# First four tiles: r and k turned by TensorE out of the tokens' rows, and outputs made in x's layout

## The edit

In the first four tiles the transposed copy of r and k is no longer loaded. TensorE turns them out of the tokens' rows by matmuls against the identity into PSUM, in tiles of 64 columns for even heads (so that rows 48 to 63 are written too), and VectorE scales them out of PSUM into the tiles where the loads went. GpSimd's product r*u, which overwrites r, now waits for the turn. The outputs are made with v as the stationary operand, in blocks of 32 features, straight in the layout of x; a block that lies across two heads takes the odd head's half from a copy of v padded with zeros (`early_mixed`) and the even head's half by a second matmul. The copy of the outputs and their transposes are gone. Besides: the loads of w go first and on two queues; there are 19 warming matmuls instead of 37; the lower-half diagonals of tiles 2 and 3 are GpSimd's; the updates of tiles 1 to 3 stand behind the first `hidden` of the block; the half tables are written by ScalarE instead of GpSimd; the attention for the second block starts one step later; and `outputs` of the slots has fewer waits.

```diff
-WARM_FIRST = 6
-WARM, WARM_WAIT, WARM_FIRST_OUTPUT = 26, 3, 5
+WARM_FIRST, WARM, WARM_WAITS = 6, 8, (3, 1, 2, 3, 1, 1)
...
-            return ((5, 6), (0, 1), (2, 3), (4, 7))[j] if early(i) else (7, 6) if isinstance(i, int) and i == J else (7, HB0 + j % 2)
+            return ((5, 6), (0, 1), (4, 7), (2, 3))[j] if early(i) else (7, 6) if isinstance(i, int) and i == J else (7, HB0 + j % 2)
...
+        def early_bank(j):
+            return (5, 1, 4, 2)[j]
+        def turned_banks(j):
+            return 2 if j else 0
...
+            sp.wait_ge(init_dve, 1)
+            sp.dma_start(w_col[HB:HB + D, 0, :], w_cols[1]).then_inc(ld_w, 16)
             load_rows(0, 0)
-            sp.wait_ge(init_dve, 3)
-            load_rk(0, 0)
             load_rows(1, 1)
-            sp.wait_ge(pool_ready, 1)
-            load_rk(1, 1)
+            load_v(0)
             load_rows(2, 2)
-            sp.wait_ge(pool_ready, 2)
-            load_v(0)
-            load_rk(2, 2)
+            load_v(1)
             load_rows(3, 3)
-            load_rk(3, 3)
-            for j in range(1, J):
-                load_v(j)
+            load_v(2)
+            load_v(3)
...
-                if early(i) and j == 0:
-                    pool.wait_ge(u_ready, 1)
+                if early(i):
+                    if j == 0:
+                        pool.wait_ge(u_ready, 1)
+                    pool.wait_ge(early_turned, j + 1)
...
             decayed(0, 0)
-            pool.wait_ge(diag_ready, 2 * J - 2)
-            pool.wait_ge(early_y_done, 1)
+            diagonal(2)
             diagonal(3)
-            decayed(1, 1)
             pool.wait_ge(w1_hi_done, 1)
             nc.gpsimd.tensor_tensor(win_lo[:, 0:W1C], raw(0), f32(win_hi[:, 0:W1C]), ALU.subtract).then_inc(w1_lo_done, 1)
-            for j in range(2, J):
+            for j in range(1, J):
                 decayed(j, j)
-            pool.wait_ge(early_y_done, J)
-            nc.gpsimd.memset(halves, 0.0).then_inc(attn_zeroed, 1)
-            tables()
-            pool.wait_ge(rkT_scaled, J)
+            pool.wait_ge(scores_done, J)
...
+            act.wait_ge(init_dve, 1)
+            act.dma_start(w_col[0:D, 0, :], w_cols[0]).then_inc(ld_w, 16)
             act.dma_start(u_all[0:1], u_row.partition_broadcast(1)).then_inc(ld_u, 16)
-            act.wait_ge(init_dve, 2)
-            for half in range(2):
-                act.dma_start(w_col[half * HB:half * HB + D, 0, :], w_cols[half]).then_inc(ld_w, 16)
...
-                for half in range(j // 3, 2):
+                for half in range(j // 2, 2):
...
-            def early_copy(j):
+            def mixed(j):
+                act.wait_ge(ld_v[j], 16)
+                if j == 0:
+                    act.wait_ge(mixed_zeroed, 1)
+                odd = rkv_of(j, j)[:, 2].rearrange("p (q n) -> p q n", n=2 * D)[:, :, D:D + BLOCK // 2]
+                nc.scalar.activation(early_mixed[j][:, :, BLOCK // 2:], odd, ACT.Copy).then_inc(mixed_ready, 1)
...
             def scale(j):
-                loaded(dve, 0, j, j)
+                dve.wait_ge(early_turned, j + 1)
                 if j == 0:
                     dve.wait_ge(k_decayT_ready, 2)
-                nc.vector.tensor_tensor(rk_of(j, j)[0:KR], rk_of(j, j)[0:KR],
+                b = turned_banks(j)
+                nc.vector.tensor_tensor(rk_of(j, j)[0:KR], ps[0:KR, b:b + 2],
                                         decay[0:KR].rearrange("p a q n -> p a (q n)"), ALU.mult).then_inc(rkT_scaled, 1)
...
+                    if attention and weights and f == 2:
+                        dve.wait_ge(half_tables, 5)
+                        attend(J, 0)
                     if weights and f + W1_EARLY < NW1:
                         w1_lo(f + W1_EARLY)
-                    if attention and weights and f == 1:
-                        dve.wait_ge(attn_zeroed, 1)
-                        dve.wait_ge(pool_ready, POOL_TABLES)
-                        attend(J, 0)
...
             mask(2, 2)
+            early_lo(0)
             mask(3, 3)
-            early_lo(0)
-            update_state(0, 0)
             early_lo(1)
             early_lo(2)
-            update_state(1, 1)
             early_lo(3)
-            update_state(2, 2)
-            update_state(3, 3)
+            update_state(0, 0)
             dve.wait_ge(w1_lo_done, 1)
             w1_lo(1)
+            for j in range(1, J):
+                update_state(j, j)
             w1_lo(2)
...
+            def early_turn(j):
+                rows = rkv_of(j, j).rearrange("p a n -> p (a n)")
+                pe.wait_ge(ld_rkv[j], 16)
+                for a in range(2):
+                    for q in range(PAIRS):
+                        for half in range(2):
+                            first, n = a * DM + (2 * q + half) * D, D if half else HB
+                            last = nc.tensor.matmul(ps[half * HB:half * HB + n, turned_banks(j) + a, q * C:(q + 1) * C],
+                                                    rows[:, first:first + n], ident[:], start=True, stop=True,
+                                                    skip_group_check=True)
+                last.then_inc(early_turned, 1)
             def early_outputs(j):
-                for h in range(H):
-                    last = nc.tensor.matmul(ps[:, bank, h * D:(h + 1) * D], a[h % 2][:, h // 2],
-                                            rkv_of(j, j)[:, 2, h * D:(h + 1) * D], start=True, stop=True)
+                for b in range(KT * BLOCKS):
+                    part, h = b % 3, 2 * (b // 3) + (b % 3 > 0)
+                    if part == 1:
+                        source = early_mixed[j][:, b // 3]
+                    else:
+                        source = v[:, b * BLOCK:(b + 1) * BLOCK]
+                    nc.tensor.matmul(to(b), source, a[h % 2][:, h // 2], start=b < BLOCKS, stop=part != 1,
+                                     skip_group_check=True)
+                for q in range(PAIRS):
+                    b = 3 * q + 1
+                    last = nc.tensor.matmul(to(b)[0:BLOCK // 2], v[:, b * BLOCK:b * BLOCK + BLOCK // 2], a[0][:, q],
+                                            start=False, stop=True, skip_group_check=True)
                 last.then_inc(early_y_done, 1)
-            def early_transposes(j):
...
             def outputs(i, j, g, f, last):
-                pe.wait_ge(state_ready, (NB - 1) * J if last else i)
-                pe.wait_ge(mid_ready, i - J + 1)
                 pe.wait_ge(masked, 2 * i + 2)
...
                 hidden(g, 0, weights)
+                if weights:
+                    for j in range(1, J):
+                        update_early(j)
...
                     if attention and weights and f == 0:
                         pe.wait_ge(state_ready, J)
-                        pe.wait_ge(rkT_scaled, J + 1)
+                    if attention and weights and f == 1:
                         pe.wait_ge(k_dec_ready, J + 1)
                         update_chunks(J, 0)
                         scores_ahead(J, 0)
...
-            scores(0, 0)
+            pe.wait_ge(pool_ready, POOL_SETUP)
+            early_turn(0)
+            pe.wait_ge(u_ready, 1)
+            early_turn(1)
             pe.wait_ge(k_decayT_ready, 2)
-            pe.wait_ge(pool_ready, POOL_SETUP)
...
-            warm(2, WARM_WAIT)
+            scores(0, 0)
+            warm(0, WARM_WAITS[0])
             scores(1, 1)
-            warm(2, WARM_FIRST_OUTPUT)
+            early_turn(2)
             early_outputs(0)
+            pe.wait_ge(k_decay_ready, 2)
             scores(2, 2)
-            warm(6, WARM_WAIT)
+            warm(6, WARM_WAITS[1])
+            early_turn(3)
+            warm(6, WARM_WAITS[2])
             early_outputs(1)
-            pe.wait_ge(k_decay_ready, 2)
             scores(3, 3)
-            early_transposes(0)
             update_early(0)
+            warm(0, WARM_WAITS[3])
             early_outputs(2)
+            warm(0, WARM_WAITS[4])
             early_outputs(3)
-            early_transposes(1)
-            update_early(1)
-            early_transposes(2)
-            update_early(2)
-            early_transposes(3)
-            update_early(3)
+            warm(0, WARM_WAITS[5])
             block_of(0, True, True)
```

More of the change, by code:

```diff
@@ L53 @@
 EPS_SUM, EPS_VAR = 1e-9, 1e-6
-WARM_FIRST = 6
-WARM, WARM_WAIT, WARM_FIRST_OUTPUT = 26, 3, 5
-POOL_SETUP, POOL_TABLES = 7, 11
-POWERS_DONE, SETUP = 12, 14
+WARM_FIRST, WARM, WARM_WAITS = 6, 8, (3, 1, 2, 3, 1, 1)
+POOL_SETUP = 5
+POWERS_DONE, SETUP = 11, 13
 SMALL = 7
@@ L157, in loaded @@
             if early(i):
-                engine.wait_ge((ld_rk, ld_rkv)[what][j], (32, 16)[what])
+                engine.wait_ge(ld_rkv[j], 16)
             elif what == 0:
-                engine.wait_ge(ld_rk[j % 2], (i - j % 2) * 16)
+                engine.wait_ge(ld_rk[j % 2], (i - j % 2) * 16 - 32)
             else:
@@ L170, in build @@
         early_k_decay = state_ahead[:].rearrange("p a (q n) -> p (a q) n", n=D)
```

(123 more changed lines are left out.)

## The computation

```python
# attention: batch 4, 8 heads, 768 tokens, head 48; all float32
for t in range(S):
    cur = np.einsum('bhd,bhe->bhde', u[None] * kt, vt)
    y[:, :, t] = np.einsum('bhd,bhde->bhe', rt, state + cur)
    state = w[None, :, :, None] * state + np.einsum('bhd,bhe->bhde', kt, vt)
x = y as (3072 tokens, 384)
h = relu(x @ w_in); x2 = (h * h) @ w_out                  # 384 -> 2048 -> 384
h = x2 @ w_in2; solu = h * softmax(h)                     # 384 -> 1024
out = layernorm(solu) * g_ln @ w_out2                     # 1024 -> 384
```

## Baseline

| | before |
|---|---|
| median of 3 runs | 676.47 us (676.15 to 677.99) |
| the profiled execution's own time, its span | 679.26 us, 677.5 us |
| TensorE (PE) busy, share of the span | 669.6 us, 99% |
| VectorE (DVE), ScalarE (ACT), GpSimd (POOL) busy | 433.1, 279.3, 193.8 us |
| share of PE in the chain that ended last | 95% |
| warming matmuls ahead of the first block | 37, the first 20 of one row 6.62 us |
| products r*u and *k of the first tile on GpSimd | 1.00 us and 1.01 us |
| scores of the first tile on PE | 13.06 to 14.22 us |
| decay tables transposed on PE, end | 15.83 us |

### Profiler output for the unedited kernel

One profiled execution on the slowest core, in us unless ns is written; L12 is line 12 of the kernel. 1 busy time (PEld: TensorE's weight loads), 2 busy tenths in 40 slices (PEclk: granted clock), 3 DMA queues, 4 the chain that ended last, 5 costly groups with the idle time before them and its releaser, 6 DMA issues.

```text
span 677.5 us, 14918 instructions
## 1 busy us (share of the span) xinstructions
PE 669.6 (99%) x5577; PEld 568.0 (84%) x5577; DVE 433.1 (64%) x764; ACT 279.3 (41%) x448; POOL 193.8 (29%) x179
## 2 busy tenths in 40 slices
PE   8989999999999999999999999999999999999998
PEld 6868888888888888888888888888899999999998
DVE  7598775454545555454644434467788888888873
ACT  3554444232333234233432234444445555555552
POOL 8663343043403342233303301000132333333310
PEclk9899999999999999999999999999999999999999
DMA  8535542133302440222203220130144444444431
GB/s 238 179 98 157 171 134 79 40 114 91 87 0 81 106 120 18 80 83 81 82 22 104 64 86 1 32 93 32 63 148 161 152 161 147 147 147 155 156 131 46
DMA packets 46345, 69.25 MB, mean 102 GB/s; under 512 B 4961, under 2 KB 35170, under 8 KB 46306
## 3 DMA queue, kind: packets, MB, share of 16 engines
q1 hardware_dynamic: 44448, 63.99, 30.8%
q10 hardware_dynamic: 1858, 4.72, 2.4%
HBM read 48.50 MB, written 20.19 MB: 101 GB/s over the span
## 4 chain that ended last, share of the span: by engine, by line
PE 95%; DVE 3%; issue 1%; DMA 0%; ACT 0%; ACTq 0%; DVEq 0%
PE ps L1052 18%; PE ps L1054 17%; PE ps L1053 17%; PE ps L1236 15%; PE ps L1280 10%; PE ps L1286 5%; PE ps L1047 2%; PE ps L1044 2%; PE ps L1043 2%; PE ps L1157 1%; PE ps L1088 1%; PE ps L1150 1%; PE ps L1077 1%; PE ps L1111 1%; PE ps L1067 1%
## 5 line engine op out<-in xcount | busy, mean ns | idle before, releaser
L883 DVE SCALAR_TENSOR_TENSOR ps<-ps,relus 128x512 f32<-128x512 f32 x96 | 67.0, 698 | 176.0 <-ACT relus L635 176.0
L635 ACT ACTIVATE relus<-ps 128x512 f32<-128x512 f32 x96 | 57.4, 598 | 240.4 <-PE ps L1054 232.2
L491 POOL TENSOR_TENSOR rkT<-rkT,decay 112x512 f32<-112x512 f32 x40 | 51.7, 1314 | 228.9 <-DMA rkT<-rk 228.8
L1052 PE MATMUL ps<-xT_hi,win_hi 128*128 128x512 f32 x270 | 105.0, 389 | 0.0
L1053 PE MATMUL ps<-xT_lo,win_hi 128*128 128x512 f32 x270 | 105.0, 389 | 0.0
L1054 PE MATMUL ps<-xT_hi,win_lo 128*128 128x512 f32 x270 | 105.0, 389 | 0.0
L1052 PE MATMUL ps<-g_hi,wout_hi 128*128 128x512 f32 x252 | 100.6, 399 | 2.0 <-DVE g_lo L887 2.0
L1054 PE MATMUL ps<-g_hi,wout_lo 128*128 128x512 f32 x252 | 98.2, 390 | 0.0
L1053 PE MATMUL ps<-g_lo,wout_hi 128*128 128x512 f32 x252 | 98.1, 389 | 0.0
L1236 PE MATMUL ps<-win_hi,xs 128*128 128x512 f32 x288 | 81.3, 391 | 0.0
L528 POOL TENSOR_TENSOR xs<-x2T,xs 128x384 fp32r<-128x384 f32 x24 | 24.4, 1018 | 165.4 <-ACT xs L680 165.4
(11 more groups left out here) (179 smaller groups left out, 1153.6 us busy)
## 6 DMA issues: line engine op xcount, KB each, us to landing
rkv<-tok SPq DMA_DIRECT2D x20, 576.0 KB, 5.0
ln_turned<-rkT SPq DMA_DIRECT2D x22, 512.0 KB, 2.6
rkT<-rk SPq DMA_DIRECT2D x44, 192.0 KB, 3.4
xT_hi<-ln_turned SPq DMA_DIRECT2D x44, 128.0 KB, 2.6
xT_lo<-ln_turned SPq DMA_DIRECT2D x44, 128.0 KB, 2.6
out<-rkv SPq DMA_DIRECT2D x24, 192.0 KB, 2.4
x_heads<-y_heads SPq DMA_DIRECT2D x40, 96.0 KB, 4.1
xT<-x_heads SPq DMA_DIRECT2D x20, 192.0 KB, 2.4
```

The costliest lines, as they stand in the source:

```text
L491: last = nc.gpsimd.tensor_tensor(mine, mine, decay[0:KR, a, :, HALF // 2:HALF // 2 + HALF].unsqueeze(2).to_broadcast([KR, PAIRS, 2, HALF]) ...
L635: nc.scalar.activation(relu, ps[:, HB0 + f % 2], ACT.Relu).then_inc(relu_done, 1)
L883: nc.vector.scalar_tensor_tensor(out=square, in0=square, scalar=0.0, in1=relu, op0=ALU.max, op1=ALU.mult).then_inc(square_done, 1)
L1052: nc.tensor.matmul(out_ap, w_hi, x_hi, start=first, stop=False)
```

## Timing with the edit

New time over old: 1.0106, so slower.

The changed kernel takes 684.43 us (median of 4 runs, 683.74 to 685.45) against 676.79 us for the kernel before (now 4 runs, 676.15 to 677.99): a ratio of 1.0106, 95% interval 1.0092 to 1.012. It is 7.6 us slower.

What follows compares the result with a forecast made beforehand. TensorE was taken to bound the kernel behind the first four tiles; an earlier block, later attention and a removed stall, less 1.6 us of updates, left about 1 us of gain plus a little from slots: 675.3 us, range 672.8 to 678.4.

Steps and rivals of the forecast that it cites:

- The change can act only in the first 53 us: Whole kernel: TensorE bounds it behind the first four tiles, so only the front and two short first-block stalls can change.
- The table chain starts earlier, and the first scaling with it: Head: with w loaded first, VectorE's table chain (waiting until 5.26 us) and first scaling (11.08 us) start about 0.8 us earlier.
- The turns cost 2.2 us a tile, the outputs 2.2 us: First four tiles: 16 new TensorE matmuls a tile, 8.7 us in all; outputs in x's layout 2.2 us against 1.88.
- The block begins near 34.5 us, the updates then take 1.6 us, the 1.48 us stall goes: First block: starts near 34.5 us, not 34.74; updates of tiles 1 to 3 add about 1.6; stall at 50.76 us goes.
- A little from fewer waits in the slots: Slots of the blocks: fewer waits add a little, unsized, to the gain of about 1 us.
- The way to the other side: Ahead of the block: clock falls again and earlier, or GpSimd chains the last masks; 3 us more, 679.3 us; slower 0.20.

## Review

### Why the prediction was wrong

The forecast was 675.3 us (672.8 to 678.4), a gain of about 1 us made ahead of and in the first block. The kernel took 684.43 us, 7.6 us more than before.

**The main cause.** The change moved the loop over the middle blocks to another place in TensorE's instruction stream, and there its start must be loaded anew at each of the two jumps back. The branch that jumps back takes 3.47 and 3.68 us instead of 0.21 to 0.24, with a load of 16 KB of code inside it. TensorE idles 1.89 and 2.09 us behind the jumps, and behind each the granted clock then stands at half for 3.4 us; iterations take 77.53 and 77.89 us instead of 73.68, 8.06 us in all, which is the loss of 7.6 us and a little more. 181 idle instructions (semaphore increments on which nothing waits) ahead of the loop, and nothing else, took it away: 18 pieces of code, of 16 KB each, loaded from the first jump back to the loop's end became none, and the kernel came out at 676.1 us, 0.9949 (0.9928 to 0.997) of the kernel before beside it. 258 such instructions brought it back (685.2 us, ratio 1.009), and 96 in the kernel before, without any of the change, gave that kernel the same gaps (ratio 1.0069). In the changed kernel the whole loop is loaded again, nine pieces an iteration, but inside it only the two jumps show TensorE idle with no releaser.

The loop's first instruction, counted among TensorE's in the trace, and what is left of that number when whole pieces of 256 are taken off (modulo 256):

| kernel | first instruction | modulo 256 | pieces loaded from the first jump back to the loop's last branch | ratio to before |
|---|---|---|---|---|
| changed, 181 more | 2,804 | 244 | 0 | 0.9949 |
| before, fewer waits | 2,301 | 253 | 0 | 0.9986 |
| before | 2,317 | 13 | 0 | 1 |
| changed | 2,623 | 63 | 18 | 1.0106 |
| changed, 258 more | 2,881 | 65 | 18 | 1.009 |
| before, 96 more | 2,413 | 109 | 18 | 1.0069 |

That the loop's place decides is shown by these rows. How many pieces can be held is worked out only in part. A loop of 1,677 instructions is 6.55 pieces long, one of 1,695 is 6.62, so each lies in seven or in eight pieces by where it starts. If the pieces' borders stood at multiples of 256 of this count, the rows would not sort: the held loops with starts at 244 and 253 would lie in eight pieces, and those at 63 and 65, which are loaded anew, in seven. The borders need not stand there, since the count is that of the trace. If a loop is held in seven pieces and not in eight, the kernel before (held) and the changed kernel (not) alone put the borders 53 to 84 instructions ahead of those multiples, and with any border in that range the four other kernels sort rightly too: all three held loops lie in seven pieces, all three others in eight. The nine pieces loaded an iteration fit eight of the loop and one behind it. No run here measures the borders or counts the pieces held.

The Trainium skill, "Runtime: NRT & Kernel Launch", section "Instruction fetch mechanics", gives TensorE a store of 128 KiB, 2,048 instructions, which by an estimate from these figures is eight pieces, and it says that the next page is fetched while the current one runs. By that estimate seven of the eight would be left to the loop. The same section of the Trainium skill also speaks of only two cache lines, with 32 KiB beside them, and of a window of two pages. For TensorE the trace differs: the kernel before jumped back over 1,695 instructions twice with no load at all.

**"The change can act only in the first 53 us."** This is the step that failed: it put the loading of code at nothing, and the two jumps back, with the load that each waits for and the lower clock behind it, cost 8.06 us between 183 and 339 us. The step held for the engines' work, but not for the code: each instruction added ahead of a loop moves the loop. The profile before had the clue: 27 loads of code on its page, and in its trace none between 174.5 and 334 us.

**The table chain starts earlier, and the first scaling with it.** The forecast had both 0.8 us earlier. For the start the direction was right and the size was not: 2.55 us earlier (2.71 us against 5.26). The scaling came at 10.16 us against 11.08, 0.9 us earlier and so about as forecast, but by luck: it now waits 4.72 us for the turns.

**The turns cost 2.2 us a tile, the outputs 2.2 us.** The turns (r and k transposed by TensorE) were right: 4.81 us for the first two, 1.96 for each of the others, 8.73 us against 8.7 forecast. The outputs of the first tile, from 18.30 to 19.38 us, took half of the estimate: 32 instructions with 32 or 16 stationary columns took 1.08 us, and as many of the third tile's turn, with 64 or 48, took 1.96.

**The block begins near 34.5 us, the updates then take 1.6 us, the 1.48 us stall goes.** Measured: 32.55 us, 1.2 us (34.80 to 36.01), and it went, with a new one of 1.09 us at the block's first `project` (the product with `wout`). The terms that the forecast gave numbers for add up to 0.1 us (0.24 for the earlier block and 1.48 for the stall, less 1.6), not to its 1 us; the rest stood on the attention that comes one step later, to which it gave no number. At the first slot of that block the changed kernel stands at 53.07 us, the kernel before at 55.03: 2 us ahead in these two profiles, where 1 was forecast.

**But how much of that is the change's is open.** In the profile before, the clock fell to half for 3.4 us ahead of the block. In two other profiles with the old work ahead of the block (the kernel before with fewer waits in its slots, and with 96 idle instructions more) it did not fall, and the block began at 32.29 and 32.89 us, the first slot at 52.65 and 53.67. Against those the new front gains nothing that a single profile can show. Over seven runs the changed kernel with 181 idle instructions, its loop in a good place, is 0.5% faster than the kernel before (0.9949, 0.9928 to 0.997). The mean granted clock of each execution is on record and bears on this: of the 22 of the kernel before, nine at 0.999 or 1.0 have a median of 677.44 us, and thirteen at 0.995 to 0.997 one of 679.17; all seven of the changed kernel so placed stand at 1.0 (676.1 us), and so, at 0.999 or 1.0, do six of ten of the kernel before with fewer waits (676.19 us over all ten, 675.89 for these six). So a part of the 0.5% goes with a clock that falls less often, and a shorter front is not shown.

**A little from fewer waits in the slots.** Nothing that can be told from the noise: in the kernel before with the waits alone removed the iterations stayed at 73.7 us, and the ratio was 0.9986 (0.9967 to 1.0005).

**The way to the other side.** For a slower kernel the forecast named a clock that falls ahead of the block, and a chain of GpSimd. The clock stood at 1.00 there. GpSimd did hold up the third mask (VectorE waited 1.40 us for its diagonal), but the block still began 2.2 us earlier. The kernel came out slower for neither of the two reasons.

### What to carry to other kernels

When a kernel has a loop whose body is many pieces of code long, read the row of instruction loads before and after every change, also of a change that stays ahead of the loop; an idle time called "issue" just behind a jump back, with loads beside it and a branch that takes 3.4 us or more instead of 0.2, points to the loop's place and not to the change's work. Before such a change is judged, shift the loop by part of a piece with idle instructions, where the engine's sequencer has time, and judge it at the better place: here 181 of them turned a ratio of 1.0106 into 0.9949. Then compare profiles whose clock fell in the same places.

### What the hardware showed that was not expected

181 or 258 idle instructions ahead of its loop made 676.1 or 685.2 us of one kernel; of these 9.1 us the profiles show 7.0 behind the two jumps back (iterations of 76.34 and 77.99 us instead of 73.68), so the place of the loop alone is most of it. A branch back took 0.21 to 0.24 us in the three kernels whose loop was held, and 3.42 to 3.77 us in the three where it was not; in all six of these a load of 16 KB began about 1 us into the branch and was in after 2.06 to 2.39 us. By the iterations such a jump cost 2.5 to 2.7 us where the clock stayed up, and 3.8 to 4.3 us where it fell to half for 3.4 us behind the gap; it fell behind both jumps of the changed kernel, and behind one of two in the other kernels with gaps.
